# Two large weights loaded whole and split during the attention, in a fused recurrence, expert attention and feed-forward kernel

**Profiler page.** The page is one execution under the profiler, slowest core; times in us unless marked ns, Lnnn a source line. Parts: engine busy times, 40 slices in busy tenths (PEclk is TensorE's granted clock), DMA queues, the critical chain, the costliest instruction groups (busy, mean ns, idle before and its releaser), DMA issues.

```text
span 779.4 us, 17058 instructions
## 1 busy us (share of the span) xinstructions
PE 723.8 (93%) x6922; PEld 669.9 (86%) x6922; DVE 439.7 (56%) x1056; ACT 364.7 (47%) x838; POOL 150.3 (19%) x175
## 2 busy tenths in 40 slices
PE   4988988885989999999999999989999999999998
PEld 3776767775977999998889999977999998889998
DVE  6889988893867622256664222666622256764221
ACT  4687787873566411235652212566411245652210
POOL 4667776772001100000110000001100000110000
PEclk8799999998999999999999999999999999999999
DMA  6666768756000200000010000000100000000000
GB/s 163 193 151 146 199 155 225 161 99 145 1 1 1 62 21 12 11 21 1 1 41 23 21 21 6 16 1 2 61 21 11 11 21 1 2 1 3 19 22 20
DMA packets 102207, 40.83 MB, mean 52 GB/s; under 512 B 86000, under 2 KB 101488, under 8 KB 102128
## 3 DMA queue, kind: packets, MB, share of 16 engines
q1 hardware_dynamic: 101856, 38.55, 19.4%
q0 software_dynamic: 272, 1.18, 0.6%
HBM read 30.19 MB, written 9.54 MB: 51 GB/s over the span
## 4 chain that ended last, share of the span: by engine, by line
PE 69%; DVE 13%; ACT 7%; issue 5%; SPq 2%; DMA 2%; DVEq 0%; POOL 0%; ACTq 0%; POOLq 0%
PE sc_ps L1472 20%; PE tp L1594 19%; PE sc_ps L1609 5%; PE tp L1501 4%; PE mx_ps L1515 4%; PE tp L1472 3%; DVE suf L1003 3%; PE mx_ps L1472 3%; DVE grow L1022 3%; PE sc_ps L1484 2%; PE mx_ps L1609 2%; ACT pr L889 1%; PE sc_ps L1486 1%; DVE at L1046 1%; DVE carry L1059 1%
## 5 line engine op out<-in xcount | busy, mean ns | idle before, releaser
L977 ACT ACTIVATE hT_hi<-sc_ps 128x256 fp32r<-128x256 f32 x144 | 54.8, 383 | 192.5 <-PE sc_ps L1472 192.5
L1472 PE MATMUL sc_ps<-aT_hi,w_hi 128*128 128x256 f32 x432 | 123.1, 285 | 0.0
L1472 PE MATMUL sc_ps<-aT_hi,w_lo 128*128 128x256 f32 x432 | 122.2, 283 | 0.0
L1472 PE MATMUL sc_ps<-aT_lo,w_hi 128*128 128x256 f32 x432 | 122.2, 283 | 0.0
L1317 DVE SCALAR_TENSOR_TENSOR hT_lo<-sc_ps,hT_hi 128x256 fp32r<-128x256 f32 x144 | 60.7, 424 | 71.9 <-ACT hT_hi L977 71.3
L1594 PE MATMUL tp<-w_hi,hT_hi 128*128 128x384 f32 x288 | 97.2, 338 | 0.0
L1594 PE MATMUL tp<-w_hi,hT_lo 128*128 128x384 f32 x288 | 96.8, 336 | 0.0
L1594 PE MATMUL tp<-w_lo,hT_hi 128*128 128x384 f32 x288 | 96.7, 336 | 0.0
L763 POOL TENSOR_TENSOR spread<-coef,gate 128x256 f32<-128x256 f32 x24 | 14.2, 612 | 365.1 <-issue 325.5
L1472 PEld LDWEIGHTS sc_ps<-aT_lo,w_hi 128*128 128x128 f32 x432 | 82.2, 190 | 0.0
L1472 PEld LDWEIGHTS sc_ps<-aT_hi,w_lo 128*128 128x128 f32 x432 | 82.2, 190 | 0.0
(11 more groups left out here) (185 smaller groups left out, 1694.2 us busy)
## 6 DMA issues: line engine op xcount, KB each, us to landing
nat_w<-in_w SPq DMA_DIRECT2D x16, 288.0 KB, 3.7
nat_k<-in_k SPq DMA_DIRECT2D x16, 288.0 KB, 3.9
nat_r<-in_r SPq DMA_DIRECT2D x16, 288.0 KB, 4.8
vc<-in_v SPq DMA_DIRECT2D x32, 144.0 KB, 3.9
stage<-in_moe_w_ch SPq DMA_DIRECT2D x6, 768.0 KB, 6.4
x_scratch<-ystage SPq DMA_DIRECT2D x16, 288.0 KB, 5.0
out<-ost SPq DMA_DIRECT2D x24, 192.0 KB, 1.9
xs<-x_scratch SPq DMA_DIRECT2D x3, 1152.0 KB, 5.8
```

What stands on the lines that cost most here:

```text
L977: nc.scalar.activation(hT_hi[:, n % FT, :], sc_ps[:, n % 4 // 2, n % 2, 0:TF], ACT.Relu).then_inc(h_hi, 1)
L1472: last = pe.matmul(o, a, c, start=(i == 0), stop=(i == len(ops) - 1), skip_group_check=True)
```

**Timings so far.**

| what | value |
|---|---|
| median of 3 runs | 780.11 us |
| the profiled execution, its own time | 780.96 us |
| its span in the profile | 779.4 us |
| TensorE busy, of the span | 723.8 us, 93% |
| VectorE | 439.7 us, 56% |
| ScalarE | 364.7 us, 47% |
| GpSimd | 150.3 us, 19% |
| mean granted TensorE clock | 0.987 of full |
| first `x_turned` transposes, behind the recurrence | at 191.08 us |

**Task.**

```python
# stage 1: linear recurrence; B=4, H=8, S=768, D=48
for t in range(S):
    cur = einsum('bhd,bhe->bhde', u[None] * k_t, v_t)
    y[:, :, t] = einsum('bhd,bhde->bhe', r_t, state + cur)
    state = w_t[:, :, :, None] * state + einsum('bhd,bhe->bhde', k_t, v_t)
x = y.transpose(0, 2, 1, 3).reshape(B, S, 384)
# stage 2: 4 expert heads of width 64, each token keeps the top 2
for e in range(4):
    a = softmax_causal((x @ wq[e]) @ (x @ wk[e]).T / 8)
    out += gate[:, :, e] * (a @ (x @ wv[e]) @ wo[e])
# stage 3: layer norm (gain g_ln) and feed-forward, 384 -> 1536 -> 384
xn = (out - mean) / sqrt(var + 1e-6) * g_ln
result = out + relu(xn @ w_ch1) @ w_ch2
```

**Patch.** The raw weights go into `w1_raw` and `w2_raw`, which lie over `w1_lo` and `w2_lo` and are split in place; the stage serves the expert weights alone. `w_ch1` is still loaded in three portions in turns 1, 5 and 9, `w_ch2` at once behind the first load of `xs`. The expert loads are issued in turns 3 and 7. ScalarE rounds the `w_ch1` pieces in turns 4 to 12 and the `w_ch2` pieces in rounds 2 to 10 of the first batch's attention. GpSimd multiplies by the gain and subtracts for `w_ch1` behind the loop, and subtracts for `w_ch2` behind the `rstd` of slots 1 and 3 of the first batch. `key_rows` of the next unit stands ahead of `outputs(.., 0)`, and the second `triangles` moves to the end of the same turn.

```diff
+        w2_hi = sb("w2_hi", [P, FT, DM], F32R)
+        raw = ExitStack()
+        w1_raw = sb("w1_raw", [P, KT, F], on=raw)
+        w2_raw = sb("w2_raw", [P, FT, DM], on=raw)
+        raw.close()
         w1_lo = sb("w1_lo", [P, KT, F], F32R)
-        w2_hi = sb("w2_hi", [P, FT, DM], F32R)
         w2_lo = sb("w2_lo", [P, FT, DM], F32R)
...
             def load_expert(n):
-                sp.wait_ge(stage_lo, max(IN_LOOP, IN_LOOP + n - 1))
-                sp.wait_ge(w2_split, IN_LOOP)
+                if n == 2:
+                    sp.wait_ge(stage_lo, 1)
...
+            EXPERTS_AT = 3, 7
...
                 if inner(un) and i == 1:
-                    sp.wait_ge(stage_lo, b * CUTS)
-                    sp.wait_ge(w2_split, b * CUTS)
-                    sp.dma_start(stage[:, 0, 0:F], w_ch1[bass.ds(b * P, P), :]).then_inc(stage_in[0], 16)
-                    sp.dma_start(stage[:, 1, 0:FG * DM].rearrange("p (t n) -> p t n", n=DM),
...
+                    sp.dma_start(w1_raw[:, b, :], w_ch1[bass.ds(b * P, P), :]).then_inc(raw_in[0], 16)
+                if un in EXPERTS_AT:
+                    load_expert(EXPERTS_AT.index(un))
...
-                if not inner(un) and i == 1:
-                    load_expert(0)
-                    load_expert(1)
...
             load_expert(2)
+            sp.wait_ge(x_first, 16)
+            sp.dma_start(w2_raw[:, :, :], w_ch2.rearrange("(t p) n -> p t n", p=P)).then_inc(raw_in[1], 16)
...
+            def low(n, b, part):
+
+                here, hi, lo = ffn_piece(b, n, part)
+                pool.wait_ge(raw_hi[n], b * CUTS + part + 1)
+                if n == 0:
+                    pool.tensor_tensor(here, here, gain[:, b:b + 1].to_broadcast([P, CUT]),
+                                       ALU.mult).then_inc(raw_scaled, 1)
+                    pool.wait_ge(raw_scaled, b * CUTS + part + 1)
+                pool.tensor_tensor(lo, here, hi.bitcast(F32), ALU.subtract).then_inc(raw_lo[n], 1)
...
             def turn(un, b, i):
                 if i >= 1:
-                    triangles(un - 1, i - 1, 1)
                     diagonal(un - 1, b, i - 1)
                 if exists(un + 1):
                     diagonal_sums(un + 1, b, i + 1)
                     triangles(un, i, 0)
                     keys(un + 1, i + 1)
-                if inner(un) and i >= 2:
-                    low(ffn_piece(b, 1, i - 2), b * (2 * CUTS) + (i - 2) * 2 + 1)
+                    triangles(un, i, 1)
...
+            LOW_AT = {1: range(5), 3: range(5, IN_LOOP)}
...
+            for b in range(KT):
+                for part in range(CUTS):
+                    low(0, b, part)
...
                     pool.tensor_tensor(rstd[:, par], vare[:, par], power[:, :], ALU.pow).then_inc(rstd_ok, 1)
+                    if b == 0 and slot in LOW_AT:
+                        for n in LOW_AT[slot]:
+                            low(1, *divmod(n, CUTS))
...
+            RAW_HIGH_1, HIGH_AT = 4, 2
...
-                if inner(un) and i >= 2:
-                    for j in range(2):
-                        high(ffn_piece(b, j, i - 2), j, b + 1)
+                if RAW_HIGH_1 <= un < RAW_HIGH_1 + IN_LOOP:
+                    raw_high(0, *divmod(un - RAW_HIGH_1, CUTS))
...
+                    if b == 0 and HIGH_AT <= rd < HIGH_AT + IN_LOOP:
+                        raw_high(1, *divmod(rd - HIGH_AT, CUTS))
...
                 if exists(un + 1):
                     sums(un + 1)
-                if inner(un) and i >= 2:
-                    low(ffn_piece(b, 0, i - 2), b * (2 * CUTS) + (i - 2) * 2)
...
+                if exists(un + 1):
+                    key_rows(un + 1)
                 if i >= 1:
                     outputs(un - 1, i - 1, 0)
-                if exists(un + 1):
-                    key_rows(un + 1)
                 pairs(un, i, 1)
...
+                if b == 0:
+                    pe.wait_ge(raw_lo[0], IN_LOOP)
...
+                    if b == 0 and m == 0:
+                        pe.wait_ge(raw_lo[1], IN_LOOP)
```

More of the change, by code:

```diff
@@ L210, in build @@
         khn_ok = sem("khn_ok")
-        w2_split = sem("w2_split")
+        raw_in = [sem("raw_in0"), sem("raw_in1")]
+        raw_scaled = sem("raw_scaled")
+        raw_hi = [sem("raw_hi0"), sem("raw_hi1")]
+        raw_lo = [sem("raw_lo0"), sem("raw_lo1")]
         suf_ok = sem("suf_ok")
@@ L294, in build @@
         IN_LOOP = CUTS * (B - 1)
-        NP = IN_LOOP + 3
         def ffn_piece(b, n, part):
-            hi, lo = ((w1_hi, w1_lo), (w2_hi, w2_lo))[n]
+            here, hi, lo = ((w1_raw, w1_hi, w1_lo), (w2_raw, w2_hi, w2_lo))[n]
             cols = bass.ds(b * F + part * CUT, CUT)
-            return (stage[:, n, part * CUT:(part + 1) * CUT], hi[:, :, :].rearrange("p t n -> p (t n)")[:, cols],
-                    lo[:, :, :].rearrange("p t n -> p (t n)")[:, cols], None if n else gain[:, bass.ds(b, 1)])
+            return [x[:, :, :].rearrange("p t n -> p (t n)")[:, cols] for x in (here, hi, lo)]
         def expert_piece(n):
@@ L307, in expert_piece @@
             t, c = (KT, KT, EP)[n], (2 * QW, VW, DM)[n]
-            return stage[:, n % 2, 0:t * c].rearrange("p (t n) -> p t n", n=c), hi[:, :, :], lo[:, :, :], None
+            return stage[:, n % 2, 0:t * c].rearrange("p (t n) -> p t n", n=c), hi[:, :, :], lo[:, :, :]
         def expert_loads(n):
@@ L326, in landed @@
         def landed(n):
-            return B - 1 + sum(len(expert_loads(m)) for m in range(n % 2, n + 1, 2))
+            return sum(len(expert_loads(m)) for m in range(n % 2, n + 1, 2))
         PREP = 3
@@ L529, in turn @@
                 if inner(un) and i == 1:
-                    sp.wait_ge(stage_lo, b * CUTS)
-                    sp.wait_ge(w2_split, b * CUTS)
-                    sp.dma_start(stage[:, 0, 0:F], w_ch1[bass.ds(b * P, P), :]).then_inc(stage_in[0], 16)
-                    sp.dma_start(stage[:, 1, 0:FG * DM].rearrange("p (t n) -> p t n", n=DM),
-                                 w_ch2[bass.ds(b * (FG * P), FG * P), :].rearrange("(t p) n -> p t n", p=P)
-                                 ).then_inc(stage_in[1], 16)
+                    sp.dma_start(w1_raw[:, b, :], w_ch1[bass.ds(b * P, P), :]).then_inc(raw_in[0], 16)
+                if un in EXPERTS_AT:
+                    load_expert(EXPERTS_AT.index(un))
                 if exists(un + 3):
@@ L825, in states, with high, raw_high @@
                                          scale=whole[:, i % HP, c:c + 1]).then_inc(state_ok, 1)
[L827 to L832, removed]
-                else:
-                    nc.scalar.activation(hi, staged, ACT.Copy, scale=scale).then_inc(stage_hi, 1)
+            def high(n):
+                staged, hi, _ = expert_piece(n)
+                act.wait_ge(stage_in[n % 2], 16 * landed(n))
+                nc.scalar.activation(hi, staged, ACT.Copy).then_inc(stage_hi, 1)
+            def raw_high(n, b, part):
+                here, hi, _ = ffn_piece(b, n, part)
+                act.wait_ge(raw_in[n], 16 if n else 16 * b + 16)
+                if n == 0:
+                    nc.scalar.activation(hi, here, ACT.Copy, scale=gain[:, b:b + 1]).then_inc(raw_hi[n], 1)
+                else:
+                    nc.scalar.activation(hi, here, ACT.Copy).then_inc(raw_hi[n], 1)
+            RAW_HIGH_1, HIGH_AT = 4, 2
+            assert RAW_HIGH_1 + IN_LOOP < NU and HIGH_AT + IN_LOOP < ROUNDS
             for j in range(PREP):
@@ L864, in turn @@
                         padded(b, j, i + 2)
-                if inner(un) and i >= 2:
-                    for j in range(2):
-                        high(ffn_piece(b, j, i - 2), j, b + 1)
+                if RAW_HIGH_1 <= un < RAW_HIGH_1 + IN_LOOP:
+                    raw_high(0, *divmod(un - RAW_HIGH_1, CUTS))
                 if not inner(un) and i == HP - 2:
-                    high(expert_piece(0), 0, landed(0))
+                    high(0)
             turns(act, turn)
@@ L873, in _ @@
             states(NU - 1, HP - 1)
-            high(expert_piece(1), 1, landed(1))
+            high(1)
             def p_out(b, rd):
@@ L984, in _ @@
             xt_out(0)
-            high(expert_piece(2), 2, landed(2))
+            high(2)
             sequences(walk)
@@ L1073, in stage_free, with low @@
                 dve.wait_ge(y_stored[i % 2], (b * (HP // 2) + i // 2) * 16)
-            def low(piece, n):
-                staged, hi, lo, scale = piece
+            def low(n):
+                staged, hi, lo = expert_piece(n)
                 dve.wait_ge(stage_hi, n + 1)
[L1078 to L1082, removed]
+                dve.tensor_tensor(lo, staged, hi.bitcast(F32), ALU.subtract).then_inc(stage_lo, 1)
             def in_range():
@@ L1326, in _ @@
             y_half(NU - 1, HP - 1, 0)
-            low(expert_piece(0), 2 * IN_LOOP)
+            low(0)
             y_half(NU - 1, HP - 1, 1)
@@ L1330, in _ @@
             for n in (1, 2):
-                low(expert_piece(n), 2 * IN_LOOP + n)
+                low(n)
```

(5 more changed lines are left out.)

**After the run.** The kernel now needs 1.5% more time.

The changed kernel took 792.97 us (median of 4 runs, 792.11 to 796.63) against 780.62 us of the kernel before (4 runs, 779.93 to 785.02). The ratio is 1.0153, with a 95% interval of 1.0111 to 1.0195: slower by 12 us. The profiled execution of the kernel after took 796.63 us, the slowest of its runs, so the stalls read from it are rather on the large side.

The account below looks back on a forecast made before the run. The prediction took VectorE to set the loop's pace and summed 780.1 - 13 - 6 - 1 + 5 + 1 + 7 + 1.5 = 774.6 us. It predicted 774.5 us, range 766 to 782.

Parts of the forecast that it names:

- The 18 operations on `w_ch1`: First batch's attention: GpSimd's 18 operations on w_ch1 fit before its first spread, so they add nothing to the sum.
- The nine `w_ch2` pieces: First batch's attention: five pieces behind the second rstd and four before the last pair delay GpSimd's spreads, 7 us together.
- ScalarE's nine roundings between exponentials: First batch's attention: ScalarE's nine pieces between exponentials cost 1 to 2 us, entered as 1.5.
- Nine turns of the loop: Loop over sixteen units: VectorE has no weight pieces left, so nine turns fall from 10.80 to 9.35 us, 13 us less.
- one turn 1 us more: Loop: 1 us less at the turn whose pad copies now wait for the two big loads.
- the issues ahead of the row loads: Loop, turns 3 and 7: expert issues ahead of row loads bring 5 us back; the almost full queue costs 1 more.
- The end of the loop: Last turns: expert loads leave SyncE's queue, shortening GpSimd's 6.12 us idling for the last diagonal sums; 6 us less.
- The earlier turning of the key rows: Loop: turning key rows earlier changes nothing, since their copy waits in ScalarE's order.
- The way named for the other side: Queue paces the loop near 10.3 us a turn, experts stall it 8 us, attention stalls reach 13 us: about 783 us.

**Why the prediction was wrong.**

The forecast was 774.5 us, faster by 6; the kernel became 12 us slower. The main cause is GpSimd's share of the splits, which the change moved from the recurrence into the first batch's attention. With both groups of its operations cut to 8 of 512 columns the kernel is 20.9 us faster than the change (ratio 0.9885 instead of 1.0153), and faster than the kernel before. The groups cost 9.6 and 11.3 us by themselves, and these add up. Against the forecast, the traces show a miss of 21 us in four places: 8 us in the loop, which was to gain 8 and gained nothing; 4 us at the end of the loop; 7.6 us from the `w_ch1` operations, which were priced at nothing; and 1.5 us from the `w_ch2` pieces and the roundings, 10.0 us instead of 8.5.

- **The 18 operations on `w_ch1` were said to be free, since they fit before GpSimd's first spread.** This step failed: it is a cost put at nothing. They did fit: the last ended at 210.9 us, the spread came at 233. But VectorE works at the same time, on the path: its copies of the keys' high part (`k_hi`), 0.72 us a pair alone, took up to 2.55 us beside them, and the subtraction `wo_lo` 1.79 instead of 0.95, so TensorE idled 4.12 us before the first scores and then ran at 1.2 GHz for 6 us. With the operations cut away the copies took 0.72 us, the wait was gone, the clock stayed at 1.00, and 9.6 us came back, though all of `w_ch2` was still loaded. By itself this would not have made the change a gain: the ratio was then 1.0030. The Trainium skill, "SBUF — State Buffer", section "Who interferes with whom", says that GpSimd's ports are VectorE's second pair, that copies and casts in the fast two-port modes and instructions with two SBUF inputs contend for it, and that an instruction with at most one SBUF input outside these modes doesn't. The trace agrees instruction by instruction: the copies and the two-input `wo_lo` were slowed, and `k_lo` and `q_both`, whose other operand is in PSUM, kept 1.12 and 2.28 us a group.

- **The nine `w_ch2` pieces were said to hold up two spreads, 7 us together.** The mechanism was right and the term too small. Five pieces ran 6.31 us from 246.48, and GpSimd's `spread`, for which TensorE waits, began at 252.74, behind them; the four others ran 5.07 us ahead of the third pair's. Taken out alone they gave back 11.3 us; the traces show 8.5 us of longer gaps between the pairs' transposes, with TensorE's clock at 0.53 and 0.62 behind the first of the waits, and 1.5 us behind the third pair, where it was 0.72 of full over 6 us. The forecast counted the waits and not the clock behind them.

- **ScalarE's nine roundings between exponentials, 1 to 2 us.** They cost nothing of note: without GpSimd's pieces but with these roundings, the second and third pair came 15.55 and 14.77 us after the one before, against 15.52 and 14.59 in the kernel before.

- **Nine turns of the loop were to lose 1.45 us each, 13 us, and one turn 1 us more, while 5 + 1 us were to come back for the issues ahead of the row loads.** The pace was right, 9.34 us in a turn that nothing delays. The turn of 12.0 us that was to lose the 1 us more took 12.2 in the profiled run. The term for what comes back failed, being far too small: in the profiled run turns 5, 7, 8, 9 and 11 lost 14.2 us together, and the loop's last growth scan starts at 168.21 us, where it did before (168.33). With the expert loads moved back to the end of the loop the stalls of turns 5 and 9 vanished, yet turn 7 took 11.94 us and turn 11 14.03, both two turns behind a load of 768 KB; the kernel was 6.9 us faster than the change. With nine small loads in place of the three large ones besides it was no faster (3.8 us slower, give or take 4), and from turn 7 to turn 12 the loop took 10 to 12.7 us a turn. So it isn't the place of one burst: SyncE's queue came round in 8.9 to 9.7 us in turns with nothing extra, so it can keep pace with VectorE's 9.34 and has little to spare, and in 10.8 us on average with one extra load in each. The slower loop before, at 10.8 us, had hidden that. Whether the serial order of the issues or the bytes make the longer round stays open.

- **The end of the loop was to gain 6 us.** It gained 2.1: `x_turned` came at 188.95 us instead of 191.01. The load of the last diagonal sums was issued 1.9 us earlier, 177.94 instead of 179.82, but what reads it started only at 184.63, 6.7 us later; before it was 6.9. The usual time of this load, from issue to landing, is 3.3 us (the median before). It runs beside the 1152 KB load of `xs` that is issued just ahead of it, at 177.49, but that this delays it isn't shown: with the `w_ch2` subtractions taken out, in the same order, what reads it started 3.9 us behind its issue.

- **The earlier turning of the key rows changes nothing.** This held: with it undone the ratio was 1.0124 instead of 1.0153, intervals overlapping, at 9.34 us a turn as well.

The way named for the other side, a queue-paced loop with attention stalls of 13 us, ending at 783 us, had both places right: from the first growth scan to the last, the turns of the changed kernel took 10.41 us on average. It was 10 us short: where it had 13 us of stalls the traces show 17.6, of which 7.6 are what GpSimd does to VectorE. One thing stays open. The kernel without GpSimd's splits is 9.0 us faster than the kernel before (4.9 to 13.0 by its interval), while the two traces are 4.0 apart. The last growth scan of the changed kernel and of four others with the same loads in the loop started at 168.21, 165.32, 164.53, 166.03 and 168.26 us, so how hard the loop stalls differs by some 4 us between traces, and why was not followed.

**What to carry to other kernels.**

Before moving elementwise work to an idle GpSimd, look at what VectorE executes at that time: here copies on the critical path went from 0.36 us to as much as 1.27 us each, and a subtraction with both inputs in SBUF from 0.95 to 1.79. Work queued on an in-order engine ahead of a short operation that TensorE awaits costs its full length less the slack ahead of that operation, and here TensorE's idling was paid a second time in the lower clock behind it. A faster turn is worth only what the slowest serial round allows, so read the period of the DMA queue beside that of the busiest engine before counting the gain.

**What the runs showed of the hardware.**

- GpSimd's subtractions kept their length when they met VectorE's copies, 1.27 to 1.30 us for eight of the nine of 128x512; it was VectorE that paid, 2.55 us for a pair of copies of 0.72. The ninth took 1.89 us beside `wo_lo`, which took 1.79 instead of 0.95, so there both paid.
- After 4.12 us without a matmul, TensorE was granted 0.50 of its clock from 214 to 220 us; after a wait of 5.8 us in the run without the `w_ch2` subtractions it was 0.50 from 207 to 213. In the run without the `w_ch1` operations the wait was absent, and it was 1.00 from 203 to 225 us.
- Spreading 2.3 MB of loads evenly over nine turns brought nothing over three bursts: 1.0114 (1.0073 to 1.0154) against 1.0065 (1.0036 to 1.0095) of the kernel before.
